# Last stage's second product with W_out standing in the array: output transposed in PSUM, turned by VectorE

**Trace summary.** One profiled execution on the slowest core, in us unless ns is written; L12 is line 12 of the kernel. 1 busy time (PEld: TensorE's weight loads), 2 busy tenths in 40 slices (PEclk: granted clock), 3 DMA queues, 4 the chain that ended last, 5 costly groups with the idle time before them and its releaser, 6 DMA issues.

```text
span 967.0 us, 19179 instructions
## 1 busy us (share of the span) xinstructions
PE 936.2 (97%) x7508; PEld 875.4 (91%) x7508; DVE 452.0 (47%) x991; ACT 227.8 (24%) x549; POOL 429.4 (44%) x377
## 2 busy tenths in 40 slices
PE   6989889999999999999999899999999999999998
PEld 5877679999999999999999889989999899998997
DVE  3577755454333323232333465545446455455333
ACT  3777621111111111111111121111111211211111
POOL 3167876997777777685949236100101001000000
PEclk9999979999999999999999899999999999999999
DMA  9799766968484848484632552212202102110000
GB/s 172 155 197 247 247 221 215 266 157 217 110 216 110 218 110 218 110 220 90 178 86 61 186 160 81 66 47 63 87 22 87 55 33 76 55 44 23 34 1 33
DMA packets 158799, 120.18 MB, mean 124 GB/s; under 512 B 67312, under 2 KB 133904, under 8 KB 158720
## 3 DMA queue, kind: packets, MB, share of 16 engines
q1 hardware_dynamic: 111664, 80.58, 31.1%
q10 hardware_dynamic: 41232, 19.64, 9.5%
q0 software_dynamic: 5824, 18.91, 5.9%
HBM read 79.37 MB, written 39.71 MB: 123 GB/s over the span
## 4 chain that ended last, share of the span: by engine, by line
PE 85%; DMA 5%; SPq 5%; DVE 2%; issue 1%; POOL 1%; ACTq 0%; ACT 0%; DVEq 0%; POOLq 0%
PE PS L1996 21%; PE PS L1881 21%; PE PS L1863 20%; PE PS L1980 20%; SPq L594 3%; SPq L572 2%; DMA x_in<-x_sorted 1%; DMA k_later<-in_k_dram 1%; PE PS L1745 1%; POOL x_sorted L847 1%; DMA yb<-y_sorted,slot 1%; DMA noise_sb<-in_moe_noise_dram 1%; DMA y_sorted<-y_sb 0%; DMA x_sorted<-x_cur,slot_cur 0%; PE PS L1661 0%
## 5 line engine op out<-in xcount | busy, mean ns | idle before, releaser
L1881 PE MATMUL PS<-hs_room,W 128*128 128x256 f32 (+6 forms) x1536 | 227.2, 299 | 1.6 <-DVE hs_room L1395 1.6
L1863 PE MATMUL PS<-xs,W 128*128 128x256 f32 (+6 forms) x1536 | 228.4, 300 | 0.0
L1996 PE MATMUL PS<-W,gs 128*128 128x512 f32 x864 | 217.1, 396 | 1.4 <-DVE gs L1596 1.4
L1863 PEld LDWEIGHTS PS<-xs,W 128*128 128x128 f32 x1536 | 215.7, 190 | 0.4 <-issue 0.4
L1881 PEld LDWEIGHTS PS<-hs_room,W 128*128 128x128 f32 x1536 | 214.1, 189 | 1.9 <-DVE hs_room L1395 1.8
L1980 PE MATMUL PS<-x2s,W 128*128 128x384 f32 x1152 | 215.4, 336 | 0.0
L1980 PEld LDWEIGHTS PS<-x2s,W 128*128 128x128 f32 x1152 | 202.4, 188 | 8.5
L1996 PEld LDWEIGHTS PS<-W,gs 128*128 128x128 f32 x864 | 161.3, 188 | 32.3 <-issue 2.1
L1395 DVE SCALAR_TENSOR_TENSOR hs_room<-PS,hs_room 128x256 fp32r<-128x256 f32 (+6 forms) x128 | 59.5, 465 | 221.9 <-ACT hs_room L1071 221.8
L1071 ACT ACTIVATE hs_room<-PS 128x256 fp32r<-128x256 f32 (+6 forms) x128 | 53.3, 417 | 336.0 <-PE PS L1863 302.4
L808 POOL TENSOR_TENSOR W<-stage,ones_f 128x1024 fp32r<-128x1024 f32 (+1 forms) x56 | 85.7, 1539 | 85.2 <-PE PS L1881 78.6
(11 more groups left out here) (161 smaller groups left out, 610.5 us busy)
## 6 DMA issues: line engine op xcount, KB each, us to landing
stage<-in_moe_w_dram SPq DMA_DIRECT2D x36, 512.0 KB, 4.7
stage<-in_moe_w_dram SPq DMA_DIRECT2D x112, 128.0 KB, 3.5
x_sorted<-zeros SPq DMA_DIRECT2D x7, 1280.0 KB, 6.4
out_dram<-o_sb SPq DMA_DIRECT2D x18, 256.0 KB, 2.1
vD<-in_v_dram SPq DMA_DIRECT2D x68, 64.0 KB, 3.2
y_sorted<-y_sb ACTq DMA_DIRECT2D x32, 128.0 KB, 2.4
stage<-in_moe_w_in_dram SPq DMA_DIRECT2D x32, 128.0 KB, 3.6
stage<-in_moe_w_out_dram SPq DMA_DIRECT2D x8, 512.0 KB, 5.1
```

What stands on the lines that cost most here:

```text
L1863: last = nc.tensor.matmul(HP_[:, c % 2, 0:n], W[:, par, 0, b, at:at + P], xs[part][:, a, kd, 0:n], start=start, stop=(kd == KD - 1 and (a, ...
L1881: last = nc.tensor.matmul(y_bank(part, m)[:, 0:n], W[:, par, 1, b, at:at + P], hs[:, c % 2, a, 0:n], start=(c == 0 and (a, b) == PASSES[0] ...
L1996: last = nc.tensor.matmul(OP[:, tt, :], gs[:, c % 2, a, tt * P:(tt + 1) * P], W[:, 1, c // FC, b, at:at + DM], start=(c == 0 and (a, b) == ...
```

**Starting point.**

- time, median of 3: 964.65 us (964.24 to 965.59)
- the profiled execution's own time: 968.79 us
- its span in the profile: 967.0 us
- mean granted clock of TensorE: 0.989 of full
- busy: TensorE, VectorE, GpSimd, ScalarE: 97%, 47%, 44%, 24%
- last stage, from the first product's start: about 560 us to the end

**Reference program.**

```python
def _moe2_ref(x, w_in, w_out) -> np.ndarray:   # x: 2304 x 512, w_in: 512 x 2048, w_out: 2048 x 512
    h = x @ w_in
    relu6 = np.clip(h + 3.0, 0.0, 6.0)
    g = h * relu6 / 6.0
    return (g @ w_out).astype(np.float32)
```

**Change tried.** In the second product W_out's 128x128 blocks now stand in the array and the activations of the 384 tokens move: twelve matmuls of 384 columns for a chunk in place of nine of 512, into four banks (one for each 128 output features) that hold the output transposed. VectorE turns each bank by blocks of 32x32 into `o_sb`, behind the first chunk of the next group, where ScalarE copied before. The features of W_out are put in another order when it is split (`w2_piece`, in two pieces a chunk), so that blocks of 32 come out in place. A group is stored in four transfers, each from 32 partitions with runs of 128 numbers, once all four banks are turned, with one semaphore. The fourth bank was the mix's scratch; the mix now works in place in `ya`.

```diff
--- before.py
+++ after.py
@@ -255,7 +255,7 @@
     yb = ff("yb", [P, GT, DM])
     gs = ff("gs", [P, 2, 2, GN], F32R)
     ff.at += 4 * (2 * F - 4 * GN)
-    o_sb = ff("o_sb", [P, GT, DM])
+    o_sb = ff("o_sb", [P, GT * QUADS, P])
     hc = ff("hc", [P, 2, GN])
     ff.at += 2 * GN * 4
     x2s = [ff(f"x2s{i}", [P, 2, KD, GN], F32R) for i in (1, 0)][::-1]
@@ -285,7 +285,7 @@
 
         H2P = PS[:, 0:2, 0:GN]
         G6 = PS[:, 5:7, 0:GN]
-        OP = PS[:, 2:5, :]
+        OT = [PS[:, i, 0:GN] for i in (2, 3, 4, 7)]
 
         s_pool = sem("s_pool")
         s_ident = sem("s_ident")
@@ -390,7 +390,7 @@
         g_split = sem("g_split")
         o_full = sem("o_full")
         o_moved = sem("o_moved")
-        o_stored = [sem(f"o_stored{i}") for i in range(GT)]
+        o_stored = sem("o_stored")
 
         block = ctx.enter_context(nc.Block())
 
@@ -733,12 +733,11 @@
                 for tt in range(GT):
                     if GT * (gi + 1) < TILES:
                         x2_quads(GT * (gi + 1) + tt, tt)
-                for tt in range(GT):
-                    T = GT * gi + tt
-                    sp.wait_ge(o_moved, T + 1 + GT)
-                    sp.dma_start(out[T * P:(T + 1) * P, :], o_sb[:, tt, :]).then_inc(o_stored[tt], 16)
-            for i in range(GT):
-                sp.wait_ge(o_stored[i], 16 * (TILES // GT + 1))
+                sp.wait_ge(o_moved, KD * (gi + 2))
+                for b in range(QUADS):
+                    sp.dma_start(out[GN * gi:GN * (gi + 1), b * P:(b + 1) * P].rearrange("(a w) c -> w a c", w=QW),
+                                 o_sb[b * QW:(b + 1) * QW]).then_inc(o_stored, 16)
+            sp.wait_ge(o_stored, 16 * QUADS * (TILES // GT + 1))
 
         @block.gpsimd
         def _(pool):
@@ -954,7 +953,7 @@
             pool.wait_ge(out_ready, QCH)
             for c in range(QCH, SCH):
                 pool.wait_ge(stage_full[c % STAGES], stage_count(E + 1, c))
-                split(1, c, (E + 1) * SCH + c - QCH + 1, expert=False)
+                split(1, c, (E + 1) * SCH + c - QCH + 1)
             for T in range(2 * GT, TILES):
                 gather(T)
 
@@ -963,7 +962,7 @@
 
             for i in range(2):
                 act.sem_inc(padded[i], 1)
-            act.sem_inc(o_moved, GT)
+            act.sem_inc(o_moved, KD)
 
             for r in range(TK):
                 for hh in range(2):
@@ -1131,7 +1130,10 @@
                 act.wait_ge(y_full, y_count(E, 0) + 1)
                 act.wait_ge(more_y, MORE * E + 1)
                 act.wait_ge(stage_full[c], stage_count(E + 1, c))
-                nc.scalar.copy(W[:, 1, 0, 0, c * CH:(c + 1) * CH], stage[:, c, :]).then_inc(out_half, 1)
+                for i in range(2):
+                    last = nc.scalar.copy(w2_piece(W[:, 1, 0, 0, c * CH:(c + 1) * CH], i, 2, True),
+                                          w2_piece(stage[:, c, :], i, 2, False))
+                last.then_inc(out_half, 1)
 
             def expert(e, i, par, first=False, last=False):
                 for c in range(FC):
@@ -1192,12 +1194,6 @@
                 act.wait_ge(g6_done, u + 3)
                 nc.scalar.activation(gs[:, c % 2, 0, :], G6[:, c % 2, :], ACT.Copy, scale=1.0 / 6.0).then_inc(ghi_done, 1)
 
-            def move_o(gi):
-                for tt in range(GT):
-                    act.wait_ge(o_full, GT * gi + tt + 1)
-                    act.wait_ge(o_stored[tt], 16 * gi + 16)
-                    nc.scalar.copy(o_sb[:, tt, :], OP[:, tt, :]).then_inc(o_moved, 1)
-
             def two_groups(gp, first=False, last=False):
                 for par in range(2):
                     gi = 2 * gp + par
@@ -1208,7 +1204,6 @@
                         if c in X2_IN and not (last and par == 1):
                             tt = X2_IN.index(c)
                             x2_hi(GT * (gi + 1) + tt, tt, 1 - par)
-                    move_o(gi)
 
             two_groups(0, first=True)
             with act.Fori(1, GPAIRS - 1) as gp:
@@ -1227,8 +1222,7 @@
             dve.sem_inc(more_stored, 16)
             dve.sem_inc(x2_split, 1)
             dve.sem_inc(g6_done, 2)
-            for i in range(GT):
-                dve.sem_inc(o_stored[i], 16)
+            dve.sem_inc(o_stored, 16 * QUADS)
 
             nc.vector.memset(vD[:, :, :, :, D:VW].rearrange("p t a h o -> p (t a h) o"), 1.0).then_inc(v_ones, 1)
             nc.vector.memset(wgn[:, :, 2 * E:P // KD], 0.0).then_inc(g_clear, 1)
@@ -1425,7 +1419,7 @@
                 Tn = T if gi is not None else T[0]
 
 
-                part = Y[:, tt, :] if gi == 0 else XTP
+                part = Y[:, tt, :] if gi == 0 else ya[:, tt, :]
                 nc.vector.tensor_scalar(part, ya[:, tt, :], gate[:, 0, bass.ds(Tn, 1)], None, ALU.mult).then_inc(mix_a, 1)
                 dve.wait_ge(mix_a, Tn + 1)
                 if gi == 0:
@@ -1599,8 +1593,17 @@
             def out_lo(c):
                 at = slice(c * CH, (c + 1) * CH)
                 dve.wait_ge(out_half, c + 1)
-                nc.vector.tensor_tensor(W[:, 1, 0, 1, at], stage[:, c, :], W[:, 1, 0, 0, at].bitcast(F32), ALU.subtract)\
-                    .then_inc(out_ready, 1)
+                for i in range(2):
+                    last = nc.vector.tensor_tensor(w2_piece(W[:, 1, 0, 1, at], i, 2, True), w2_piece(stage[:, c, :], i, 2, False),
+                                                   w2_piece(W[:, 1, 0, 0, at].bitcast(F32), i, 2, True), ALU.subtract)
+                last.then_inc(out_ready, 1)
+
+            def move_o(gi):
+                dve.wait_ge(o_stored, 16 * QUADS * (gi + 1))
+                for m in range(KD):
+                    dve.wait_ge(o_full, KD * gi + m + 1)
+                    nc.vector.transpose(o_sb[:, :, m * QW:(m + 1) * QW], OT[m].rearrange("p (a w) -> p a w", w=QW))\
+                        .then_inc(o_moved, 1)
 
             def two_groups(gp, first=False, last=False):
                 for par in range(2):
@@ -1609,6 +1612,8 @@
                         g_chain(F2C * gi + c, c, out=0 if first and par == 0 and c == 0 else None)
                         if first and par == 0 and 1 <= c < QCH:
                             out_lo(c)
+                        if c == 0 and not (first and par == 0):
+                            move_o(gi - 1)
                         if not (last and par == 1):
                             if c in MIX_IN:
                                 tt = MIX_IN.index(c)
@@ -1623,6 +1628,7 @@
             with dve.Fori(1, GPAIRS - 1) as gp:
                 two_groups(gp)
             two_groups(GPAIRS - 1, last=True)
+            move_o(TILES // GT - 1)
 
         @block.tensor
         def _(pe):
@@ -1988,13 +1994,12 @@
                 else:
                     pe.wait_ge(w_ready, SCH * (E + 1) + (c - FC) // 2 + 1)
                 pe.wait_ge(g_split, F2C * gi + c + 1)
-                for tt in range(GT):
+                for m in range(KD):
                     if c == 0:
-                        pe.wait_ge(o_moved, GT * gi + tt + 1)
+                        pe.wait_ge(o_moved, KD * gi + m + 1)
                     for a, b in PASSES:
-                        at = (c % FC) * DM
-                        last = nc.tensor.matmul(OP[:, tt, :], gs[:, c % 2, a, tt * P:(tt + 1) * P],
-                                                W[:, 1, c // FC, b, at:at + DM],
+                        at = (c % FC) * DM + m * P
+                        last = nc.tensor.matmul(OT[m], W[:, 1, c // FC, b, at:at + P], gs[:, c % 2, a],
                                                 start=(c == 0 and (a, b) == PASSES[0]),
                                                 stop=(c == F2C - 1 and (a, b) == PASSES[-1]), skip_group_check=True)
                     if c == F2C - 1:
```

**Predicted.** TensorE was taken to bound the kernel where the change acts, with zero saving in the second product; 964.65 us plus 2.2 for the later end and 0.3 for W_out's conversions gave 967.1 us, range 965.4 to 969.2 us.

**Outcome.** Run time stayed within half a per cent, up by 0.4%.

| | before | after |
|---|---|---|
| time, median of 12 | 964.62 us | 967.72 us |
| ratio to before, 95% interval | | 1.004 (1.0026 to 1.0055) |
| the profiled execution's own time | 968.79 us | 971.71 us |
| its span in the profile | 967.0 us | 969.9 us |
| mean granted clock of TensorE | 0.989 | 0.987 |

The account below looks back on a forecast made before the run.

Parts of the forecast that it names:

- The term of the tail: End of kernel, four late transfers of 512-byte runs: ending 3.2 to 5.5 us behind first issue, 1.1 to 3.4 later; 2.2 taken.
- 36 ns for a packet: Last group's store: 1,536 packets at 36 ns each, a rate from 1,088 packets elsewhere, take 3.4 us on 16 engines.
- The strongest way to no change: Last group's store: the four stores overlap fully and the last lands 2.1 us after its own issue, giving 965.8 us.
- The saving in the product is zero: Second product: time goes by columns, both forms have 4,608 and take 2.09 us, so 96 chunks cost the same as before.
- TensorE sets the time in the stage: Last stage: its chain of waits is nothing but TensorE's matmuls, so TensorE bounds the kernel where the change acts.
- the transposes never hold it: Group's edge: VectorE's four transposes, 2.3 us at most, fit in a chunk pair of 4.18 us; no wait counted.
- The way to a higher time: Each group's edge: TensorE might wait for the transposes, some tenths of a microsecond each time.
- The first store left when the last one left before: End of kernel: storing starts only after all four transposes, about when the last store was issued before, about 964.5 us.
- The 0.3 us allowed for converting W_out in two pieces each: Ahead of the first product: W_out's conversions in two pieces each add 0.3 us, allowed without a profile row.

**Why the prediction came out right, and where its terms were off.**

**The main cause: the last store.** The kernel became slower by about 3 us (967.72 us from 964.62, ratio 1.004), and that is what the tail grew by, the way from the last matmul's end to the end of the span: 6.41 us in place of 3.18, in the trace of one execution of each kernel. Three parts of the 3.23 us are measured. 1.28 us come from the store beginning later: one wait for all four transposes, where the stores of the first two tiles used to be issued while TensorE still worked (with whole rows of 2 KB behind the same wait, the tail was 4.46 us). 0.76 us come from runs of 512 bytes in place of 2 KB (tail 5.22 us with short runs from all 128 partitions; the kernel before, with one wait and such runs for its last group alone, has 5.27). 1.19 us go with transfers that read 32 partitions each (tail 6.41 us as changed); they also write the rows in another order, which no run tells apart. The same 0.79 MB moved at some 375 GB/s before, at 285 with short runs from 128 partitions, and mostly at 170 to 185 as changed. The page SBUF — State Buffer of the Trainium skill (section "Door 1: The DMA port swizzle") says that a transfer's rate goes by how many of 16 ports its partitions reach, and that partitions 0 to 31 reach 8. The runs agree in direction, 170 to 185 GB/s from 32 partitions and 285 from 128, though the first is more than half of the second.

**The term of the tail was under-sized.** The prediction put the end between 1.1 and 3.4 us later and took the middle, 2.2; it is 3.23. It gave the end at most 5.5 us from the first store's issue; it took 5.77 (964.18 to 969.95). It counted 36 ns for a packet from transfers of another queue, which gives 3.4 us for 1,536 packets; the engines were busy for 4.2 us. That a transfer confined to 32 partitions moves more slowly was not in it. The strongest way to no change that it named, four stores overlapping fully, each landing 2.1 us after its own issue (965.8 us), fails on that: the DMA engines were full, and the stores landed 2.4 to 3.8 us after their issue.

**"The saving in the product is zero" was wrong by 2 us.** Nine matmuls of 512 columns and twelve of 384 were taken as equal, 2.09 us each, as read from two starts of the chain. The durations beside those starts, 2.10 and 2.08 us, already differed. Over 96 chunks it adds up: 4.18 us before for a pair of first and second product, 4.16 after. With TensorE's loop written out, the stretch from the second product's first matmul to the last one's end is 396.07 us, against 398.06 before (398.04 in a second trace of it, with only its last store changed): 1.99 us gained, about 0.02 us for each of 96 chunks. The granted clock of TensorE is 1.00 of full there (its 2.4 GHz level) in all of these traces, so it isn't the clock. At the same number of columns the shorter matmuls are a little faster here. Why isn't shown.

**A cost that the prediction missed gave those 2 us back.** TensorE's loop over two groups grew from 672 to 768 matmuls, each with a load of the array. Before, its second turn began without a gap, and no instruction packet of 16 KB was loaded from 690 to 830 us; now ten are loaded there, four of them within 15 us of the jump back, where TensorE stands still for 0.78 and 0.60 us; with the slower matmuls beside them, 1.96 us are lost. Written out, the loop has no gap there, and the stretch is 1.97 us shorter. In two more runs that kept the loop the pauses were there again (0.46 and 1.31 us; 0.46 and 0.76 us). The page Runtime: NRT & Kernel Launch of the Trainium skill (section "Instruction fetch mechanics") says that instructions come in blocks of 16 KiB (256 of them), that TensorE has room for 128 KiB, and that a taken branch whose target isn't in the current window of two blocks waits for a load. The size of the packets and the pauses at the jump agree. The limit does not: by the page's figures, as an estimate, the matmuls and loads of the body are 84 KiB before and 96 KiB after, both more than two blocks and less than 128 KiB, and only the longer body waited. So it is shown that the jump back in the longer body costs this time; that the body is no longer held is inferred from packets and pauses, and where the limit lies isn't shown.

**What the prediction had right.** TensorE sets the time in the stage, and the transposes never hold it: four of 0.54 us lie beside the first product, and no gap stands at a group's edge without a jump. The way to a higher time that it named, waits of TensorE for the transposes, did not come about. The first store left when the last one left before, as it said (0.65 and 0.64 us behind the last matmul's end). The 0.3 us allowed for converting W_out in two pieces each shrink to about 0.1: from the first product's start to the second's it is 5.4 us before and 5.5 after.

So that 967.1 us came so near is in part luck: the product's gain of 2.0 us and the jump's 2.0 us, both left out, cancel, and a tail 1.0 us longer than forecast stands against 0.2 us less for the conversions.

What stays open: the times of the experiments. With both causes taken away (whole rows at the end, loop written out) the kernel took 964.44 us against 965.04 before, ratio 0.9985 (0.9964 to 1.0007), an interval below that of the changed kernel (1.0026 to 1.0055, from another set of runs). With one of them taken away the times don't tell 2 us: the part ahead of this stage alone moves by more (the first product starts between 556.8 and 560.4 us in six of the traces). The split of the loss rests on the traces, one profiled execution for each kernel, in which it repeats to some hundredths of a microsecond (tails of 6.41 and 6.43, 5.27 and 5.22, 4.46 twice, stretches of 396.07 and 396.06).

**What to carry to other kernels.**

Inside the pipeline the store's form was free here (no gap of TensorE at a group's edge); behind the last matmul all of it counted. So a layout that makes the store start only when everything is ready, with short runs and few partitions in a transfer, should be priced at the end of the kernel, each of the three by itself. When a change adds instructions to a loop, look whether its second turn loads instructions again: the cost was at the jump back, and neither the number of columns nor the waits on semaphores showed it.

**What the hardware did that was not expected.**

- 4,608 columns took 2.10 us as nine matmuls of 512 and 2.08 us as twelve of 384 (pairs of 4.18 and 4.16 us).
- A loop body of 672 matmuls with their loads went round without a packet of q8; one of 768 loaded ten and cost 1.96 us at the jump (2.35 and 1.79 us in two other runs), while the written-out program loaded packets all along without a gap.
- Stores of 0.79 MB to HBM: some 375 GB/s as rows of 2 KB, 285 GB/s as runs of 512 bytes from 128 partitions, mostly 170 to 185 GB/s as the same runs from 32 partitions at a time, with 300 GB/s for a short time in the middle.
